# Layer 1's Strassen maxima read from PSUM, one low part on GpSimd, new orders in attention and layer 1

### What does this kernel compute?

```python
def _moe_ref(x, w1, w2, w3, w_out):
    h = np.maximum(np.maximum(x @ w1, x @ w2), x @ w3)     # 512 -> 768, layer 1
    return (h @ w_out).astype(np.float32)                  # 768 -> 512, layer 2

def _moe2_ref(x, w_in, w_out):
    h = x @ w_in                                           # 512 -> 2048, layer 3
    neg = h <= -1.0
    pos = h >= 1.0
    g = np.where(pos, h, np.where(neg, 0.0, (h + 1.0) ** 2 / 4.0))
    return (g @ w_out).astype(np.float32)                  # 2048 -> 512, layer 4
```

### What was edited?

In the Strassen periods whose outputs are maxima, the sums are written back into PSUM and the maximum reads them from there, where it read them from the SBUF buffer `pu1`. The first maximum comes ahead of the second sum, and the second sum, which goes into the same bank, waits for it. The low part of layer 2's first tile is made by GpSimd, behind its low part of `wo`, where VectorE made it after period 7. The lists and numbers that lay out attention and layer 1 are new; a running maximum keeps the steps of one kind in order. `layer1_part` has its waits for both banks instead of the first alone.

```diff
@@ -139,58 +139,57 @@
 FIRST = {
     "SP": """
...
     "PE": """
-        turn12 score0 turn2 score1 turn2 score2 turn10 probs0 score3 values0 probs1 score4 values1 probs2
-        part0 part1 values2 probs3 score5 values3 part2 part3 part4 part5 part6 part7 probs4 group4 probs5
-        group5 values4 score6 group6 probs6 group7 probs7 group8 values5 score7 group9 probs8 group10
-        group11
+        turn12 score0 turn2 turn2 score1 score2 turn10 probs0 score3 values0 probs1 score4 values1 part0
+        probs2 part1 values2 probs3 score5 values3 part2 part3 part4 part5 part6 part7 probs4 group4 probs5
+        group5 values4 score6 group6 probs6 group7 probs7 group8 score7 values5 group9 probs8 group10 group11
     """,
...
 LOADED_BY_ACT = "q0 mask0 q1"
 GROUP = [0.53 if n == 1 else 1.0 for n in PIECES]
 LAYER1_AT = [GROUPS * sum(GROUP[:t]) for t in range(L1_TILES)]
-SPREAD = {1: (2.28, 0.58), 2: (2.50, 6.00)}
+SPREAD = {1: (1.91, 1.19), 2: (2.50, 5.90)}
 LEAD = {1: 2, 2: 2, 3: 2, 4: 2}
-LAG = {1: (1.16, 0.84), 2: (0.27, 4.48), 3: (1.15, 1.32), 4: (6.41, 1.14)}
+LAG = {1: (3.02, 1.18), 2: (0.38, 4.58), 3: (2.97, 0.50), 4: (9.75, 2.61)}
 AROUND = {
-    "SP": {"k": ("score", -5.0), "q": ("score", -5.05), "v": ("values", -5.0), "send": ("values", -1.9), "back": ("values", -1.4)},
-    "PE": {"score": ("score", -0.10), "probs": ("probs", -0.92), "values": ("values", 0.04)},
-    "ACT": {"exp": ("score", 0.22), "safe": ("score", 0.50), "p": ("probs", 0.66), "x_hi": ("values", 0.29)},
-    "DVE": {"max": ("score", 0.18), "invert": ("score", 1.30), "turned": ("values", -2.2), "x_lo": ("values", 1.36)},
-    "POOL": {"norm": ("score", 1.40)},
+    "SP": {"k": ("score", -3.66), "q": ("score", -7.77), "v": ("values", -3.59), "send": ("values", -3.43), "back": ("values", -1.15)},
+    "PE": {"score": ("score", -0.11), "probs": ("probs", -0.94), "values": ("values", -0.05)},
+    "ACT": {"exp": ("score", 0.13), "safe": ("score", 0.62), "p": ("probs", -0.08), "x_hi": ("values", 0.38)},
+    "DVE": {"max": ("score", 0.54), "invert": ("score", 1.28), "turned": ("values", -2.20), "x_lo": ("values", 1.50)},
+    "POOL": {"norm": ("score", 0.96)},
 }
 
-STEP_APART = 0.51
+STEP_APART = 0.57
...
 AT_END = {
-    "SP": (("raw", 0, 2.0), ("raw", 1, 2.1)),
-    "ACT": (("part_hi", 0, 7.5), ("part_hi", 1, 8.5), ("ws_hi", 0, 13.5), ("part_hi", 2, 13.8), ("part_hi", 3, 14.4),
-            ("part_hi", 4, 15.0), ("part_hi", 5, 15.6), ("part_hi", 6, 16.2)),
-    "DVE": (("ws_sum", 0, 12.8), ("part_sum", 0, 13.0), ("part_sum", 1, 13.2), ("part_sum", 2, 13.6), ("part_sum", 3, 14.0),
-            ("part_lo", 4, 15.6), ("part_lo", 5, 16.2), ("part_lo", 6, 16.8)),
-    "POOL": (("part_lo", 0, 8.5), ("part_lo", 1, 9.5), ("ws_lo", 0, 13.8), ("part_lo", 2, 14.6), ("part_lo", 3, 15.4)),
+    "SP": (("raw", 0, 2.54), ("raw", 1, 1.59)),
+    "ACT": (("part_hi", 0, 7.01), ("part_hi", 1, 9.71), ("ws_hi", 0, 14.86), ("part_hi", 2, 15.07), ("part_hi", 3, 13.26),
+            ("part_hi", 4, 15.89), ("part_hi", 5, 19.71), ("part_hi", 6, 16.06)),
+    "DVE": (("ws_sum", 0, 12.74), ("part_sum", 0, 12.61), ("part_sum", 1, 12.56), ("part_sum", 2, 13.71), ("part_sum", 3, 14.27),
+            ("part_lo", 4, 15.27), ("part_lo", 5, 16.98), ("part_lo", 6, 16.91)),
+    "POOL": (("part_lo", 0, 10.13), ("part_lo", 1, 9.52), ("ws_lo", 0, 15.50), ("part_lo", 2, 17.12), ("part_lo", 3, 15.58)),
 }
 OF_PAIRS = ("k", "q", "score", "turned", "send", "back", "values", "x_hi", "x_lo")
-GROUP_AT = {"PE": 0.42, "ACT": 1.09, "DVE": 1.62}
+GROUP_AT = {"PE": 0.13, "ACT": 1.43, "DVE": 1.92}
 
 
 def spot(n):
@@ -239,8 +238,10 @@
             at = max(at, place(kind, i, near) + around)
             if (kind, i) not in begun:
                 later.append((at, kind, i))
+    due = {}
     for kind, i, at in AT_END.get(engine, ()):
-        later.append((LAYER1_AT[PLAIN - 1] + at, kind, i))
+        due[kind] = max(due.get(kind, at), at)
+        later.append((LAYER1_AT[PLAIN - 1] + due[kind], kind, i))
     for gr in range(GROUPS * PLAIN if engine in GROUP_AT else 0):
         if engine == "PE" and gr < EARLY:
             continue
@@ -706,9 +707,8 @@
 
         def layer1_part(kc, bank):
 
-            if bank == 0:
-                pe.wait_ge(x_lo, kc + 1)
-                pe.wait_ge(w_lo[kc], 1)
+            pe.wait_ge(x_lo, kc + 1)
+            pe.wait_ge(w_lo[kc], 1)
             for c in (2 * bank, 2 * bank + 1):
                 _, cols, _ = acc_of(0, c)
                 for x, (wp, xp) in enumerate(PASSES):
@@ -1226,7 +1226,9 @@
             dve.wait_ge(l1_made, PRODUCTS * p + 4 + n)
             dve.wait_ge(l1_copied, 3 * p + (1, 2, 3)[n])
             mine = pu1[:, p % 2, (0, 2, 1)[n], :]
-            to = h_out(p, n) if p < C1 // 2 else mine
+            if n == 1 and p >= C1 // 2:
+                dve.wait_ge(l1_out, outs_by(p) + 1)
+            to = h_out(p, n) if p < C1 // 2 else (c, c, d)[n]
             dve.tensor_tensor(to, (c, a, d)[n], mine, ALU.add).then_inc(l1_added, 1)
 
         def l1_larger(p, n):
@@ -1235,7 +1237,7 @@
                 dve.wait_ge(l1_added, 3 * p + n + 1)
                 if p >= C1 // 2:
                     h = h_out(p, n)
-                    dve.tensor_tensor(h, pu1[:, p % 2, (0, 2, 1)[n], :], h, ALU.max).then_inc(l1_out, 1)
+                    dve.tensor_tensor(h, sets[p % 2][1 if n < 2 else 2], h, ALU.max).then_inc(l1_out, 1)
                 return
             a, h = sets[p % 2][0], h_out(p, n)
             dve.wait_ge(l1_made, PRODUCTS * (p + 1))
@@ -1267,7 +1269,7 @@
                 layer1(*divmod(i, GROUPS))
 
         def h1_low(t):
-            after(dve, h1_lo, t)
+            dve.wait_ge(h1_lo, t)
             dve.wait_ge(h1_hi, t + 1)
             lo(h1s[:, of(t, 1), 1, :, :].rearrange("p a c n -> p (a c) n"), h1[:, :, ds(t * MTOK, MTOK)],
                h1s[:, of(t, 1), 0, :, :].rearrange("p a c n -> p (a c) n")).then_inc(h1_lo, 1)
@@ -1306,14 +1308,12 @@
                 if later < L1_PERIODS:
                     ws_sums(later)
             l1_add(p, 0)
+            l1_larger(p, 0)
             l1_add(p, 1)
-            l1_larger(p, 0)
             l1_add(p, 2)
             l1_larger(p, 1)
             l1_larger(p, 2)
             l1_larger(p, 3)
-            if p == L1_PERIODS - 2:
-                h1_low(0)
         weight_sums(0)
         h1_low(1)
         h1_low(2)
@@ -1472,6 +1472,9 @@
         pool.tensor_copy(wo1[:, 0, :, :], src).then_inc(wo1_hi, 1)
         pool.wait_ge(wo1_hi, 1)
         lo(wo1[:, 1, :, :], src, wo1[:, 0, :, :]).then_inc(wo1_lo, 1)
+        pool.wait_ge(h1_hi, 1)
+        lo(h1s[:, of(0, 1), 1, :, :].rearrange("p a c n -> p (a c) n"), h1[:, :, 0:MTOK],
+           h1s[:, of(0, 1), 0, :, :].rearrange("p a c n -> p (a c) n")).then_inc(h1_lo, 1)
 
         def w3_part(j, part):
             to, high = (w3s[j % HALF_F][:, x, :, :] for x in (1, 0))
```

More of the change, by code:

```diff
@@ L141 @@
     "SP": """
-        k0 q0 k1 mask0 q1 v1 k2 q3 q2 v3 w0 v0 k3 w1 k4 q4 v2 w2 w3 k5 q5 w4 w5 w6 w7 k6 q6 k7 q7 v4 v5 v6
-        v7 k8 q8 v8 v9 v10 v11 w8 w9 w10 w11 k9 q9 v12 v13 k10 q10
+        k0 q0 k1 mask0 q1 v1 k2 q3 q2 v3 w0 v0 k3 w1 k4 q4 v2 w2 w3 k5 q5 w5 w4 w6 w7 k6 q6 k7 q7 v4 v5 v6 v7
+        k8 q8 v9 v8 v11 w8 w9 w10 v10 w11 k9 q9 v12 v13 k10 q10
     """,
     "PE": """
-        turn12 score0 turn2 score1 turn2 score2 turn10 probs0 score3 values0 probs1 score4 values1 probs2
-        part0 part1 values2 probs3 score5 values3 part2 part3 part4 part5 part6 part7 probs4 group4 probs5
@@ L148 @@
-        group5 values4 score6 group6 probs6 group7 probs7 group8 values5 score7 group9 probs8 group10
-        group11
+        turn12 score0 turn2 turn2 score1 score2 turn10 probs0 score3 values0 probs1 score4 values1 part0
+        probs2 part1 values2 probs3 score5 values3 part2 part3 part4 part5 part6 part7 probs4 group4 probs5
+        group5 values4 score6 group6 probs6 group7 probs7 group8 score7 values5 group9 probs8 group10 group11
     """,
     "ACT": """
-        exp0 safe0 exp1 safe1 p0 exp2 safe2 x_hi0 p1 exp3 x_hi1 safe3 p2 w_hi3 x_hi2 p3 exp4 x_hi3 safe4
@@ L153 @@
-        exp5 safe5 w_hi5 group0 group1 p4 group2 group3 exp6 p5 exp7 group4 safe6 group5 safe7 x_hi4 exp8
-        p6 safe8 exp9 p7 w_hi9 safe9 w_hi10 x_hi5 w_hi11 exp10 p8 safe10 exp11
+        exp0 safe0 exp1 safe1 p0 exp2 safe2 x_hi0 p1 exp3 x_hi1 safe3 p2 x_hi2 w_hi3 p3 exp4 x_hi3 safe4 exp5
+        w_hi5 group0 group1 p4 safe5 group2 group3 exp6 p5 exp7 group4 safe6 group5 safe7 x_hi4 exp8 p6 safe8
+        exp9 p7 w_hi9 safe9 w_hi10 x_hi5 w_hi11 exp10 p8 safe10 exp11
     """,
     "DVE": """
-        max0 max1 invert0 max2 invert1 w_lo0 invert2 max3 x_lo0 w_lo1 x_lo1 invert3 max4 w_lo2 x_lo2 w_lo3
@@ L158 @@
-        max5 x_lo3 invert4 w_lo5 max6 invert5 max7 w_lo7 invert6 invert7 x_lo4 max8 group6 max9 invert8
-        group7 group8 w_lo8 invert9 max10 x_lo5 group9 max11 group10 w_lo11
```

(7 more changed lines are left out.)

### What does the profiler show before the change?

How to read it: one execution, slowest core, us unless ns; L and a number is a source line. 1 busy time by engine, 2 the same in 40 slices (tenths; PEclk the granted TensorE clock), 3 DMA queues, 4 the chain that set the end, 5 groups by cost and what they waited for, 6 DMA issues and landing times.

```text
span 747.9 us, 12629 instructions
## 1 busy us (share of the span) xinstructions
PE 724.3 (97%) x4556; PEld 639.2 (85%) x4556; DVE 375.4 (50%) x824; ACT 347.9 (47%) x820; POOL 356.9 (48%) x267
## 2 busy tenths in 40 slices
PE   8989999988999989999999999999999999999998
PEld 6988777767788867999999988999889998899986
DVE  4654455334945897354037632554554463256334
ACT  6874544541343332454155552475553455245332
POOL 4641222224464470565067762576774376257321
PEclk9999999999999998999999999999999999999999
DMA  9754666752121401020012020011120004101302
GB/s 341 272 182 139 219 216 203 229 169 84 30 77 51 126 0 57 28 84 0 0 47 68 1 85 1 0 68 47 59 83 0 1 1 131 39 0 57 113 1 85
DMA packets 42185, 63.49 MB, mean 85 GB/s; under 512 B 3472, under 2 KB 20240, under 8 KB 42128
## 3 DMA queue, kind: packets, MB, share of 16 engines
q1 hardware_dynamic: 41696, 62.27, 25.1%
q10 hardware_dynamic: 432, 0.46, 0.2%
HBM read 48.56 MB, written 14.16 MB: 84 GB/s over the span
## 4 chain that ended last, share of the span: by engine, by line
PE 86%; DVE 4%; DMA 3%; issue 3%; ACT 3%; POOL 1%; SPq 0%; ACTq 0%; DVEq 0%
PE wide L852 26%; PE bank L832 24%; PE wide L803 10%; PE wide L785 8%; PE wide L733 8%; PE bank L733 4%; PE bank L703 2%; PE wide L671 2%; ACT prob L874 1%; PE bank L785 1%; DMA p_dram<-flat 1%; DMA pT<-p_dram 1%; PE wide L716 1%; DVE h L1238 1%; DMA q<-q_dram 1%
## 5 line engine op out<-in xcount | busy, mean ns | idle before, releaser
L852 PE MATMUL wide<-w4s,gT 128*128 128x512 f32 x864 | 205.6, 391 | 0.0
L1413 POOL TENSOR_TENSOR gT<-g,gT 128x384 fp32r<-128x384 f32 x96 | 111.3, 1169 | 175.5 <-ACT gT L869 175.5
L852 PEld LDWEIGHTS wide<-w4s,gT 128*128 128x128 f32 x864 | 161.3, 188 | 32.1 <-POOL gT L1413 0.5
L832 PE MATMUL bank<-yT,w3s 128*128 128x384 f32 x1008 | 183.6, 336 | 0.0
L832 PEld LDWEIGHTS bank<-yT,w3s 128*128 128x128 f32 x1008 | 177.1, 188 | 4.1 <-DVE g L1354 0.3
L1336 DVE TENSOR_TENSOR pu<-bank,pu 128x384 f32<-128x384 f32 x72 | 40.1, 557 | 174.9 <-PE bank L832 173.0
L1054 ACT ACTIVATE g_sq<-g_sq,half 128x384 f32<-128x384 f32 x96 | 58.9, 616 | 85.4 <-DVE g_sq L1348 83.4
L733 PE MATMUL wide<-xT,w 128*128 128x512 f32 (+1 forms) x456 | 95.6, 363 | 1.1 <-DVE h L1177 1.1
L1421 POOL TENSOR_TENSOR prob<-prob,row_inv 128x512 f32<-128x512 f32 x36 | 37.4, 1040 | 112.8 <-DVE row_inv L1163 112.8
L733 PEld LDWEIGHTS wide<-xT,w 128*128 128x128 f32 x456 | 76.0, 196 | 14.5 <-DVE h L1177 1.9
L785 PE MATMUL wide<-xp,ws 128*128 128x512 f32 x324 | 77.9, 398 | 4.9 <-DVE pu L1230 4.7
(11 more groups left out here) (91 smaller groups left out, 825.3 us busy)
## 6 DMA issues: line engine op xcount, KB each, us to landing
v<-v_dram SPq DMA_DIRECT2D x36, 256.0 KB, 4.5
raw<-w_dram SPq DMA_DIRECT2D x16, 512.0 KB, 3.5
p_dram<-flat SPq DMA_DIRECT2D x12, 512.0 KB, 3.5
pT<-p_dram SPq DMA_DIRECT2D x48, 128.0 KB, 2.8
h<-moe_w_dram SPq DMA_DIRECT2D x12, 384.0 KB, 6.5
k<-k_dram SPq DMA_DIRECT2D x16, 288.0 KB, 5.2
wr<-moe_w_dram SPq DMA_DIRECT2D x18, 256.0 KB, 3.3
q<-q_dram SPq DMA_DIRECT2D x16, 256.0 KB, 4.2
```

Of the source, the lines that this page charges most:

```text
L832: mm = pe.matmul(bank[:, 0:MTOK], w3s[j % HALF_F][:, wp, W_OF[m], kc * P:(kc + 1) * P], yT[:, m, yp, kc, :], start=(m in (0, 1, 3) and kc ...
L852: mm = pe.matmul(acc4[b], gT[:, k, gp, tb * P:(tb + 1) * P], w4s[pair_f(g) % HALF_F][:, wp, f, :], start=(first and x == 0), stop=(last an ...
L1413: return pool.tensor_tensor(dst, src, high.bitcast(F32), ALU.subtract)
```

### How fast was the old version?

| | value |
|---|---|
| time, median of 3 | 745.55 us |
| the profiled execution's own time | 749.81 us |
| span of the profiled execution | 747.9 us |
| PE busy | 724.3 us (97%) |
| DVE busy | 375.4 us (50%) |
| ACT busy | 347.9 us (47%) |
| POOL busy | 356.9 us (48%) |
| chain that ended last, by engine | PE 86%, DVE 4%, DMA 3%, issue 3%, ACT 3% |
| `h<-pu,h` L1238, DVE, x18, ns of one: min, median, max | 675, 682, 7267 |

### What did the forecast say?

TensorE was taken to bound the kernel where the change acts. From 745.55 us, 7.3 us for the Strassen stall and 1.5 us for the new orders were subtracted, giving 736.8 us, range 732.0 to 740.5 us.

### Faster or slower?

Faster: a run takes 2.5% less time than it did.

The changed kernel takes 727.7 us (median of 4 runs, 726.09 to 729.93) against 745.69 us for the kernel before (4 runs). The ratio, worked out over all runs and not from the two medians, is 0.9747 with a 95% interval of 0.9698 to 0.9795. The prediction was 736.8 us with a range of 732.0 to 740.5 us: the direction holds, the gain is twice what was forecast.

A forecast was written before the change was run, and what follows sets the result against it.

The forecast's parts named there:

- The Strassen stall, 7.3 us: Strassen periods: TensorE's 4.73 us idle behind two slow maxima, plus 24 matmuls at 7.99 instead of 5.44 us, would vanish.
- The maxima at 0.7 us beside GpSimd: Strassen periods: with one input in PSUM, maxima would take about 0.7 us each while GpSimd works beside them.
- VectorE keeps up with the order sum, maximum, sum: Strassen periods: one 0.7 us operation ahead of the second sum still fits, as each TensorE product takes 1.36 us.
- The low part of layer 2's first tile on GpSimd with 3 us to spare: Before layer 2: GpSimd would take 5.3 us, ending at 284.9 us; layer 2 would start at about 288.0 us.
- The new orders of attention and layer 1, 1.5 us: Attention and layer 1: the uncertain term; some waiting goes, other waits can grow, counted as 1.5 us of gain.
- three waits of 5.6 us in all: Attention, before the value products: TensorE's three waits cost 5.6 us, of which earlier sends should take away some.
- earlier sends of the probabilities: Attention: probabilities would be sent out earlier, taking away some of the 5.6 us waited before the value products.

### Why the prediction missed its range

The prediction said 736.8 us: 7.3 us from a stall in the Strassen periods, 1.5 us from the new orders. The measured time is 727.7 us against 745.69 us.

**The Strassen stall, 7.3 us: right.** The prediction counted TensorE's idle 4.73 us and 2.55 us for the 24 slow matmuls behind it. The profile's stretch lost 4.72 us of idle time and 2.35 us of matmuls, so the second part was 0.2 us too high. It had both slow maxima beside the low part of wo; in the trace the first of them, 2.63 us, ran beside GpSimd's cast for wo, and the second, 7.27 us, beside the low part. With the Strassen part of the change alone the kernel took 739.96 us beside 747.27 us, 7.3 us less, and the stretch from the first Strassen product to layer 2 shrank from 93.45 to 86.33 us. The cause is the place of the sums: with them put back in SBUF, and all the rest of the change kept, a wait of 4.03 us came back and the kernel took 734.08 us, 6.4 us more than the changed one and as much as the kernel with the new orders and no Strassen part (734.28 us).

**The maxima at 0.7 us beside GpSimd: right.** With one input in PSUM they take 0.68 to 0.69 us in every period, during the 6.85 us low part of wo too. VectorE keeps up with the order sum, maximum, sum: the Strassen stretch has 86.38 - 86.17 = 0.2 us of idle time left.

**The low part of layer 2's first tile on GpSimd with 3 us to spare: right.** It took 5.17 us where 5.3 us were estimated, and ended 3.9 us before layer 2 began.

**The new orders of attention and layer 1, 1.5 us: wrong, and the whole miss.** With the new orders alone the kernel took 734.28 us beside 747.27 us, 13.0 us less. This term was sized from three waits of 5.6 us in all, of which "some" should go. Three things are wrong in it.

First, it took "some" of 5.6 us without working out which waits go, and did not size the rest of the stretch. TensorE idled 15.1 us ahead of the Strassen periods before the change and 7.5 us after it.

Second, it took a gap there at its own length, while the same text priced the Strassen gap with the slow matmuls behind it. In the profiled executions the idle time of that stretch fell by 7.60 us and the busy time of the same matmuls by 7.66 us. Filling the Strassen gap with useless matmuls showed that idleness is what costs the clock: the 24 matmuls behind it then took 5.74 us instead of 7.99.

Third, it named earlier sends of the probabilities, which go to DRAM and back transposed, but not what sets when they leave. In the kernel before, VectorE did: it made a pair's transpose only behind the first maximum of the next pair, 9.6 to 17.0 us behind the pair's scores, and the send left 1.27 us behind the transpose in eleven of twelve pairs. The new order has the transpose 7.2 to 7.8 us behind the scores, 12.7 us for the first pair. Moved forward alone, the transposes bring nothing, 747.62 us beside 747.21 us, because the DMA queue is then what holds the sends. It works in order: in it the return of a pair's probabilities follows that pair's send at once, the queue stood still until the send had landed (54.9 us in twelve waits), and the next send left up to 5.7 us behind its transpose. With the early transposes and the new order of the queue together, in the kernel before, these waits are 23.8 us and the kernel took 740.82 us beside 747.54 us, 6.7 of the 13 us. The kernel with all new orders needs both as well: it took 742.29 us with the queue's old order put back and 754.42 us with late transposes, instead of 734.28 us; in the latter some transposes stood later than they ever did in the kernel before. The other 6.5 us come from the remaining lists; from where in time is known, from which list is not. The queue's new order moves loads as well as returns, and which of its moves counts was not tried either.

**The main cause** of the measured 18 us, then: about two thirds are TensorE's waits and the slow clock behind them in attention and layer 1, removed by the new orders (12.3 us between the kernel with the Strassen part alone, 739.96 us, and the changed one, 727.70 us), about half of that by sending the transposed probabilities off earlier (6.7 of 13.0 us, with the transposes and the queue's order changed in the kernel before); one third is the Strassen stall, removed by letting the maxima read PSUM (6.6 us between the kernel with the orders alone, 734.28 us, and the changed one).

### What carries over to other kernels?

Where TensorE sets the time, price each of its gaps with the matmuls behind it, and read the granted clock of short stretches: a span average of 0.99 hid 10 us. Where a result goes through several in-order queues, look at each queue for the item in front of it and for what that one waits for; moving the item forward in one queue alone may bring nothing. And where a VectorE operation with both inputs in SBUF runs beside long GpSimd operations, leave one input in PSUM if a bank is free: here that took the longest maximum from 7.27 to 0.69 us.

### What did the runs show of the hardware?

A maximum with both inputs in SBUF ended just behind GpSimd's operation: beside GpSimd's low part of wo, which ran from 272.50 to 279.60 us in the kernel before, it lasted from 272.88 to 280.15 us (7267 ns). The end is 0.55 us behind GpSimd's, and a maximum by itself takes 0.68 us. With the sums back in SBUF the low part of wo ended at 265.18 us and the maximum at 265.73 us, again 0.55 us later. GpSimd took 7.10 us both times, and 6.85 us in the changed kernel. A one-input cast does it as well: the maximum of 2.63 us ended at 272.96 us, 0.54 us behind the cast of 3.10 us. A sum that reads one input from PSUM took 0.68 us beside that cast, and in the changed kernel such sums took 0.70 us beside the low part of wo. The Trainium skill, "SBUF — State Buffer", section "SBUF: two separate sides", says that the port pair which VectorE and GpSimd share is "an exclusive lock, not a bandwidth split"; these rows agree: the one that came second, the maximum, got on only when GpSimd was done.

Behind the 4.73 us gap the granted clock was 0.50, that is 1.2 GHz, from 282 to 286 us, 0.80 on average in the next 2 us, and 1.00 after that. Shorter gaps did it too: behind the 2.47 us wait before the values of pair 16, the 12 matmuls that follow the value products took 4.44 us on the critical chain, where 12 took 2.72 us elsewhere, with a granted clock of 0.65 from 155 to 158 us. But a gap of 1.44 us in the changed kernel, before a transpose at 45.47 us, left the clock at 1.00. The Trainium skill, "TensorE: Matmul & The Clock Gate", section "HAM oscillation — how this bites in real kernels", puts the penalty at half the time spent at the low clock; with 4.8 us at the low clock (4 us at 0.50, and 0.8 of the 2 us at 0.80) that gives an estimate of 2.4 us, and the same matmuls of the Strassen stretch took 88.52 - 86.17 = 2.35 us longer before the change than after it.

The cost of the same gaps isn't the same in each execution. With the old orders, the stretch ahead of the Strassen periods had 15.11 us of idle time and 186.70 us of matmuls in the profile of the kernel before, and 15.15 us and 182.54 us with the Strassen part changed. With the same order and the same idle time, these 4.2 us are how fast the same matmuls ran; the granted clock of that stretch was 0.97 and 0.99. They are as large as the 4 us by which the profiled execution of the kernel before lay above its median, which fits, but no run shows that they are the same 4 us.
